# Attention products made tile by tile, and the first four units interleaved

**Profiler page.** How to read it: one execution, slowest core, us unless ns; L and a number is a source line. 1 busy time by engine, 2 the same in 40 slices (tenths; PEclk the granted TensorE clock), 3 DMA queues, 4 the chain that set the end, 5 groups by cost and what they waited for, 6 DMA issues and landing times.

```text
span 1049.1 us, 19735 instructions
## 1 busy us (share of the span) xinstructions
PE 978.8 (93%) x7702; PEld 840.9 (80%) x7702; DVE 719.9 (69%) x1644; ACT 431.4 (41%) x926; POOL 226.8 (22%) x349
## 2 busy tenths in 40 slices
PE   5658999999998899999989998999999999899998
PEld 2125666666657899999989997999999999788887
DVE  7956788787878797896955757877878778521210
ACT  6846777777774121111125652223242333321220
POOL 0004665556468011121010031111211110000000
PEclk9878999999999899999999999999999999899999
DMA  7850643646223013021142311412123117434221
GB/s 225 250 170 2 195 140 93 197 127 198 82 84 113 2 66 127 21 91 41 41 148 93 102 42 43 139 46 87 68 64 126 46 53 231 164 137 148 93 91 40
DMA packets 79933, 110.82 MB, mean 106 GB/s; under 512 B 8928, under 2 KB 50528, under 8 KB 79840
## 3 DMA queue, kind: packets, MB, share of 16 engines
q1 hardware_dynamic: 79840, 109.56, 32.4%
HBM read 67.97 MB, written 41.56 MB: 104 GB/s over the span
## 4 chain that ended last, share of the span: by engine, by line
PE 77%; DVE 12%; issue 2%; POOL 1%; DMA 1%; ACT 1%; SPq 0%; DVEq 0%; POOLq 0%; ACTq 0%
PE bank L1475 42%; PE bank L1511 14%; PE at_score L598 9%; PE bank L1494 6%; PE at_out L614 5%; DVE at_prob L461 3%; DVE at_prob_rem L461 2%; PE at_turn_lower L568 1%; DVE t_lo L791 1%; DVE u_r L1227 1%; DVE u_lo L898 1%; DMA h_raw<-scratch_h 1%; DMA ai_bias<-scratch_bias 0%; DVE at_pt L483 0%; DVE u_w L1208 0%
## 5 line engine op out<-in xcount | busy, mean ns | idle before, releaser
L1475 PE MATMUL bank<-t_hi,u_hi 128*128 128x288 f32 x1176 | 351.1, 299 | 11.7 <-DVE t_lo L791 5.6
L1475 PE MATMUL bank<-t_hi,u_lo 128*128 128x288 f32 x1176 | 349.0, 297 | 0.0
L1475 PE MATMUL bank<-t_lo,u_hi 128*128 128x288 f32 x1176 | 347.8, 296 | 0.0
L1475 PEld LDWEIGHTS bank<-t_hi,u_hi 128*128 128x128 f32 x1176 | 222.3, 189 | 14.0 <-DVE t_lo L791 6.3
L1475 PEld LDWEIGHTS bank<-t_lo,u_hi 128*128 128x128 f32 x1176 | 223.4, 190 | 0.0
L1475 PEld LDWEIGHTS bank<-t_hi,u_lo 128*128 128x128 f32 x1176 | 222.8, 189 | 0.0
L1341 ACT COPY u_p<-bank 128x288 f32<-128x288 f32 x84 | 33.3, 397 | 279.2 <-PE bank L1475 279.2
L598 PE MATMUL at_score<-ai_qkv 64*128 64x288 f32 x640 | 104.5, 446 | 22.6 <-DVE at_low L461 16.4
L461 DVE CUSTOM_DVE_ANT_0 at_prob<-at_score,ai_bias 128x576 f32<-128x576 f32 x128 | 91.8, 755 | 41.7 <-PE at_score L598 41.6
L598 PEld LDWEIGHTS at_score<-ai_qkv 64*128 64x128 f32 x640 | 59.0, 194 | 69.0 <-DVE at_low L461 47.4
L437 POOL TENSOR_SCALAR at_prob<-at_prob,at_rinv 128x576 f32<-128x576 f32 x128 | 94.2, 749 | 83.5 <-DVE at_rinv L471 83.4
(11 more groups left out here) (100 smaller groups left out, 1635.6 us busy)
## 6 DMA issues: line engine op xcount, KB each, us to landing
ai_qkv<-in_qkv SPq DMA_DIRECT2D x16, 928.0 KB, 5.4
scratch_g<-u_r SPq DMA_DIRECT2D x24, 576.0 KB, 2.9
g_raw<-scratch_g SPq DMA_DIRECT2D x9, 1536.0 KB, 6.7
scratch_bias<-bias_out SPq DMA_DIRECT2D x36, 295.5 KB, 3.3
scratch_h<-u_r SPq DMA_DIRECT2D x12, 576.0 KB, 2.9
h_raw<-scratch_h SPq DMA_DIRECT2D x8, 864.0 KB, 4.5
ai_bias<-scratch_bias SPq DMA_DIRECT2D x16, 288.0 KB, 4.0
u_raw<-in_moe_w SPq DMA_DIRECT2D x36, 128.0 KB, 3.2
```

The costliest lines, as they stand in the source:

```text
L1475: last = nc.tensor.matmul(to, w[:, weight, kt], t[c][:, act, kt], start=(kt == 0 and s == 0), stop=(kt == 1 and s == 2))
```

**Old kernel.**

| what | value |
|---|---|
| median of 3 runs | 1052.75 us (1048.51 to 1053.44) |
| the profiled execution | 1050.91 us, its span 1049.1 us |
| TensorE, VectorE, ScalarE, GpSimd busy | 978.8, 719.9, 431.4, 226.8 us |
| position bias | to about 62 us |
| attention | 66 to about 318 us |
| attention in 100 to 150 us | TensorE 48.16, VectorE 39.90, ScalarE 36.26, GpSimd 29.53 us busy |
| one load of a unit's q, k and v | 928.0 KB, 5.4 us to landing |
| one store of the position bias | 295.5 KB, 3.3 us |
| granted TensorE clock, 60 to 100 us and 100 to 150 us | 0.74 and 1.00 |

**Task.**

```python
# B, H, S, D = 4, 8, 576, 64; q, k, v are float32
rel = pos[:, None] - pos[None, :]
x = (np.log1p(np.abs(rel)) / np.log1p(np.maximum(pos[:, None], 1)))[..., None]
bias = np.maximum(x @ w1 + b1, 0) @ w2               # S x S x H, 32 hidden
scores = q @ k.T / np.sqrt(D) + bias
attn = np.exp(scores - scores.max(-1))
attn = attn / (attn.sum(-1) + 1e-09)
x = (attn @ v)                                       # laid out as 2304 x 512
h = np.maximum(np.maximum(x @ m1, x @ m2), x @ m3)   # 512 -> 768
x = h @ m_out                                        # 768 -> 512
gate = 1 / (1 + np.exp(-(x @ w_gate)))               # 512 -> 1536
out = (gate * (x @ w_val)) @ w2_out                  # 1536 -> 512
```

**Change tried.** The product of a tile is made as soon as the tile is turned, one step later: ten matmuls of 128 queries (64 for the short tile) into the same PSUM bank, in place of twenty of 288 queries per unit. The turned probabilities are kept for two tiles and no longer for two units. ScalarE copies each tile's output, and also the turned remainder that VectorE copied once per unit. The first four units, which share one bias, run interleaved: tile 0 of each, then tile 1 of each, and so on; the other twelve run as before. Five input buffers are used and not three, four output buffers and not two, and a unit's output is stored with one transfer. The first layer's weight parts are made two units later, its weights have three slots, the fourth activation chunk has a raw buffer of its own, and some loads of later weights move.

```diff
-    LOADS = 3
+    LOADS = 5
...
-    PRODUCT = {4: (0, 0, 0, 2), 0: (1, 0, 2, 5), 1: (1, 1, 0, 2), 2: (1, 1, 2, 4), 3: (1, 1, 4, 5)}
...
+    XO = 4
...
+    turned_p = [place(f"at_pt{e}", [P, 2, STEPS, P], carried.TURNED + 2 * STEPS * P * e) for e in range(2)]
+    xo = [place(f"at_xo{e}", [P, S], carried.XO + S * e) for e in range(XO)]
...
+        next_bias = (0, *range(2 * B - 1, UNITS - 1, B))
...
-        def take_r(u):
-            nc.vector.tensor_copy(turned_p[u % 2][:, 0, FULL, REM:REM + FULL * P], turn_r[:]).then_inc(taken_r, 1)
...
+                nc.scalar.copy(to[:, 0, FULL], turn_r[:, 0:P]).then_inc(taken_r, 1)
+        def take_out(s):
+            u, i = order[s]
+            n, to = (REM if i == 0 else P), (FULL * P if i == 0 else P * (i - 1))
+            act.wait_ge(summed, s + 1)
+            if of_unit(u, False) == s + 1 and u >= XO:
+                act.wait_ge(stored[u % XO], 16 * (u // XO))
+            nc.scalar.copy(xo[u % XO][:, to:to + n], outp[:, 0:n]).then_inc(out_done, 1)
...
+        for s in range(NS):
+            if s >= 2:
+                take_out(s - 2)
+            if s + 2 < NS:
+                exps(s + 2)
+            take_lower(s)
+            ahead.scalar(act, *order[s])
+            if s == NS - 2:
+                act.wait_ge(biased, 2 * NS)
+                act.wait_ge(summed, of_unit(UNITS - 3, True))
+                ahead.scalar_end(act, 0, 1)
+        take_out(NS - 2)
+        ahead.scalar_end(act, 1, 3)
+        take_out(NS - 1)
...
-        def product(u, half, k0, k1):
+        def product(s):
+            u, i = order[s]
             e = u % given.LOADS
-            if k0 == 0:
-                pe.wait_ge(taken_lower, step(u, 3 + half) + 1)
-                pe.wait_ge(taken_upper, step(u, 3 + half) + 1)
-                wait(pe, out_done, 2 * u + half)
-            if half == 0 and k1 == STEPS:
-                pe.wait_ge(taken_r, u + 1)
-            for n in range(k0, k1):
+            pe.wait_ge(taken_lower, s + 1)
+            pe.wait_ge(taken_upper, s + 1)
+            wait(pe, taken_r, full_to[s + 1])
+            wait(pe, out_done, s)
+            for n in range(STEPS):
                 for a in range(2):
-                    at = REM * (1 - a) + HALF * half
+                    own = slice(REM * a, REM * a + REM) if i == 0 else slice(0, P)
                     keys = FULL if n == FULL else n + a * STEPS
-                    last = nc.tensor.matmul(outp[D * a:D * a + D, 0:HALF], v[e][:, 2 * FULL + a if n == FULL else FULL * a + n],
-                                            blocks(turned_p[u % 2])[:, keys, at:at + HALF], start=(n == 0), stop=(n == FULL))
-            if k1 == STEPS:
-                last.then_inc(summed, 1)
+                    last = nc.tensor.matmul(outp[D * a:D * a + D, 0:own.stop - own.start],
+                                            v[e][:, 2 * FULL + a if n == FULL else FULL * a + n],
+                                            blocks(turned_p[s % 2])[:, keys, own], start=(n == 0), stop=(n == FULL))
+            last.then_inc(summed, 1)
         pe.wait_ge(given.id_loaded, 16)
         pe.wait_ge(padded, 2)
-        for i in range(LEAD):
-            scores(0, i)
-        for u in range(UNITS):
-            for i in range(TILES):
-                if later(u, i, LEAD):
-                    scores(*later(u, i, LEAD))
-                turn_tile(u, i)
-                back, half, k0, k1 = PRODUCT[i]
-                if u - back >= 0:
-                    product(u - back, half, k0, k1)
-        for i in range(TILES - 1):
-            _, half, k0, k1 = PRODUCT[i]
-            product(LAST, half, k0, k1)
-    return Stage(sync, gpsimd, vector, scalar, tensor), AttentionEnd(UNITS, TILES, biased, taken_lower, taken_upper, taken_r, summed, out_done)
+        for s in range(LEAD):
+            scores(s)
+        for s in range(NS):
+            if s + LEAD < NS:
+                scores(s + LEAD)
+            turn_tile(s)
+            if s:
+                product(s - 1)
+        product(NS - 1)
...
+    QKV = (12608, 0, 1856, 3712, 10752)
...
+    X_RAW = (27024, 0, 27024, 44560)
+    SLOTS = ((37392, 39184), (40976, 42768), (44560, 46352))
...
-        if u in (2, 4) and i < 4:
-            self.up.weight_sum(pool, u // 2 - 1, i)
+        if u in (4, 6) and i < 4:
+            self.up.weight_sum(pool, u // 2 - 2, i)
...
-        if u in (3, 5) and i < 4:
-            self.up.weight_high(act, u // 2 - 1, i)
+        if u in (5, 7) and i < 4:
+            self.up.weight_high(act, u // 2 - 2, i)
...
-        if u in (4, 6) and i < 4:
-            self.up.weight_low(dve, u // 2 - 2, i)
+        if u in (6, 8) and i < 4:
+            self.up.weight_low(dve, u // 2 - 3, i)
...
-                sp.wait_ge(acts.lo_done[3], 6)
-                for f in range(4):
-                    load_dn(f)
             if i == up.N - 2:
-                up.raw_free(sp, up.N)
-                for f in (4, 5):
+                sp.wait_ge(up.prod, up.prod_of(up.last_set(up.N - 3), 6))
+                for f in range(KF):
...
+        pool.wait_ge(acts.lo_done[3], acts.STEPS)
...
-        x_raw = [carried.place(f"x_raw{c}", [P, DM // P, carried.CHUNK], carried.X_RAW[c % 2]) for c in range(chunks)]
...
+        x_raw = [carried.place(f"x_raw{c}", [P, DM // P, carried.CHUNK], carried.X_RAW[c]) for c in range(chunks)]
         x_loaded = [carried.space.sem(f"x_loaded{c}") for c in range(chunks)]
         ahead = Ahead(nc, carried, acts, up, x_raw, x_loaded, x_dram)
-        first, ended = attention(nc, early, B, H, S, D, x_dram, ahead)
+        order = [(u, i) for i in range(early.TILES) for u in range(B)]
+        order += [(u, i) for u in range(B, B * H // 2) for i in range(early.TILES)]
```

More of the change, by code:

```diff
@@ L317, in last_bias, with attention @@
         self.load_bias(sp, 0, self.TILES - 1)
-def attention(nc, given, B, H, S, D, x_dram, ahead):
+def attention(nc, given, order, B, H, S, D, x_dram, ahead):
     FULL, REM, TILES = given.FULL, given.REM, given.TILES
@@ L367, in attention @@
     out_done = sem("out_done")
[L368 to L389, removed]
+    stored = carried.x_stored
@@ L391, in blocks, with heads, probs, column @@
+    def heads(s):
+        return range(1) if order[s][1] == 0 else range(2)
+    rows_to = [0]
+    for s in range(NS):
+        rows_to.append(rows_to[-1] + len(heads(s)))
+    full_to = [rows_to[s] - s for s in range(NS + 1)]
+    def probs(s, a):
+        u, i = order[s]
+        return prob_rem[:, u % 4, REM:REM + S] if i == 0 else prob[:, full_to[s] % FULL, a]
+    def column(s, a):
+        return 2 * (s % RING) + a
     def blocks(t):
         return t.rearrange("p a n c -> p (a n) c")
-    def step(u, i):
-        return TILES * u + i
@@ L397, in later, with of_unit @@
-    def later(u, i, by):
-        u, i = divmod(step(u, i) + by, TILES)
-        return (u, i) if u < UNITS else None
-    def sync(sp):
[L402 to L409, removed]
+    def of_unit(u, last):
+        own = [s for s in range(NS) if order[s][0] == u]
+        return (own[-1] if last else own[0]) + 1
@@ L411, in sync, with of_tile, store @@
+    def of_tile(pair, i):
+        return [s for s in range(NS) if order[s][1] == i and order[s][0] // B == pair][-1] + 1
+    def store(sp, u):
+        pair, b = u // B, u % B
+        sp.wait_ge(out_done, of_unit(u, True))
+        sp.dma_start(x_dram[pair * P:pair * P + P, b * S:b * S + S], xo[u % XO][:]).then_inc(stored[u % XO], 16)
+    def sync(sp):
         given.last_bias(sp, S * H // P)
+        next_bias = (0, *range(2 * B - 1, UNITS - 1, B))
         for u in range(UNITS):
-            if u % B == B - 1 and u < LAST:
+            if u in next_bias:
@@ L422, in sync, with add_eps @@
             if u:
-                store(u - 1)
+                store(sp, u - 1)
             ahead.sync(sp, u)
-        store(LAST)
+        store(sp, UNITS - 1)
     def gpsimd(pool):
-        def add_eps(u, i):
-            own = slice(row(i, 0), row(i, heads(i)[-1]) + 1)
-            pool.wait_ge(exped, count(u, i, heads(i)[-1]))
+        def add_eps(s):
+            own = slice(column(s, 0), column(s, heads(s)[-1]) + 1)
+            pool.wait_ge(exped, rows_to[s + 1])
             nc.gpsimd.tensor_scalar(total_e[:, own], total[:, own], EPS, 1.0, ALU.add, ALU.mult).then_inc(eps_done, 1)
[L433 to L437, removed]
-                                        ALU.mult, ALU.mult).then_inc(normed, 1)
@@ L440, in gpsimd, with norm @@
[L440 to L444, removed]
-        for u in range(UNITS):
-            for i in range(TILES):
[L447 to L451, removed]
+        def norm(s):
+            pool.wait_ge(inverted, s + 1)
+            for a in heads(s):
+                pr = probs(s, a)
+                nc.gpsimd.tensor_scalar(pr, pr, rinv[:, column(s, a):column(s, a) + 1], 1.0,
+                                        ALU.mult, ALU.mult).then_inc(normed, 1)
@@ L453, in vector, with bias_and_min @@
```

(123 more changed lines are left out.)

187 lines of the change are left out of this document (78 added, 109 removed).

**Estimate beforehand.** Steady attention was taken as bound by two loops of about 2.9 us per step, TensorE's own work and the score buffers. The sum 1052.75 + 7.5 + 3 - 3 gave about 1060 us, range 1046 to 1074.

**After the run.** The kernel now needs 0.54% less time.

The changed kernel took 1045.49 us (median of 7 runs, 1043.8 to 1048.04) against 1052.22 us for the kernel before in the same comparison. The ratio is 0.9946, with a 95% interval of 0.9926 to 0.9966: faster by a little over half a per cent, where 1060 us was forecast. The profiled execution has a span of 1043.4 us (before: 1049.1 us).

A forecast was written before the change was run, and what follows sets the result against it.

The forecast's parts named there:

- Narrow products cost TensorE 7.5 us: Steady attention: 50 narrower matmuls per unit instead of 20 make a unit about 15.3 us, +0.5 us, times 16, +7 to +8 us.
- The score buffers' loop as a floor of 2.9 us: Steady attention: the score buffers' loop, 1.26 + 0.76 + 0.67 us with hand-overs, keeps the short tile's step at 2.9 us.
- The start costs 3 us: Start: five input loads instead of three put 1.9 MB ahead of the first bias stores, 8 us of queue; taken as +3 us.
- The move to the first layer saves 3 us: Move to first layer: fourth chunk's own raw buffer lets 3.4 us activation waits go; with the third weight slot, -3 us.
- Interleaving removes hardly any wait: Start of attention: interleaving the first four units removes hardly any wait; no term for it in the sum.
- The strongest way to the other side: Whole kernel: narrow products overlap as well as wide, even steps remove TensorE's idle time, earlier chunks save 6 us; about 1046 us.
- narrow products nearly as cheap as wide ones: Attention, first reason for 1046 us: narrow products overlap as well as the wide ones, 1.1 us per tile.
- Even steps: Attention, second reason for 1046 us: the even steps remove the rest of TensorE's idle time; no separate size given.
- the 6 us from earlier chunks: Third reason for 1046 us: the earlier chunks save 6 us.

**Why the prediction was wrong.**

**The main cause of the measured outcome.** There is no single one: the loss of 7.5 us that was forecast for narrow products did not exist, and three gains of 2 to 3 us each outweigh two costs of about 2 us. The products made tile by tile, alone in the kernel before, gave 1048.21 us beside 1050.88 us (-2.7 us). The new memory map lets the layers' matmuls run 0.6 to 0.9% faster: weights moved by 16 words in the kernel before gave 1048.77 us beside 1051.11 us (-2.3 us), and weights moved back in the changed kernel gave 1048.49 us (+2.2 us on 1046.33 us, from another comparison). One weight block of the down-projection is split earlier: split late again, the changed kernel took 1049.02 us (+2.7 us on the same 1046.33 us). Against them stand the two early input loads (+2.0 us: 1046.33 us against 1044.36 us with them held back) and the interleaving (1043.96 us without it); both costs are likely and not certain, as their intervals overlap those of the changed kernel. The sum, -2.7 - 2.3 - 2.7 + 2.0 + about 1.5 = -4.2 us, is near the -4.6 us that the changed kernel gave when it was timed again (1046.33 us beside 1050.88 us); the first timing gave -6.7 us. Each term is uncertain by one to two us, so that the sum comes so near is partly luck. In the traces the largest single piece is the down-projection, 3.9 us shorter.

**Narrow products cost TensorE 7.5 us: wrong, and the step that turned the sign.** It was assumed that 0.02 us of each 0.14 us record is fixed, so that a full tile's 20 records take 1.3 to 1.45 us and a full step 3.05 to 3.15 us. They take 1.24 us, and the steps of steady attention went from 2.98 to 2.97 us on average. A fixed part exists, but it belongs to a group of records and not to each: before, a group of 8 records took 1.12 us and one of 12 took 1.60 us, so a record of 288 columns costs 0.12 us and a group about 0.16 us, which is 0.02 us for each of 8 records. Both kernels have five groups per unit. Within a group a record takes 0.121 us at 288 columns, 0.0546 us at 128 and 0.0292 us at 64. The difference of the first two is 0.417 ns per column, which leaves 1.2 ns fixed at 128 columns and 2.5 ns at 64. The Trainium skill (TensorE: Matmul & The Clock Gate, "Wait — 56ns, not 53.3ns?") gives a fixed cost of about 2.5 ns per matmul at the full clock. The trace agrees in size, with its 1.2 and 2.5 ns. All products together were busy 94.8 us before and 98.1 us now; these 3.3 us cost nearly nothing, as TensorE's waiting for the score buffers fell by as much, from 16.4 to 13.2 us.

**The score buffers' loop as a floor of 2.9 us: right, and it held before as well.** The forecast counted five steps of 2.9 us as 14.8 us, which would be 14.5 us; measured were 14.9 us before and 14.8 us now. Even shares of the products did not shorten the steady steps by more than 0.02 us: in 98 to 285 us TensorE waited 6.0 us for the score buffers before, and 5.9 us with the tile products alone. Over all of attention this waiting fell from 16.4 to 12.5 us, but mostly in the first 30 us, which did not become shorter by it.

**The products' end: not in the forecast, and the larger part of what tile products bring.** Before, TensorE reached the first layer 6.2 us after the last turning; now it is 2.9 us, as the products of two tiles stand there and no longer those of a whole unit. With the tile products alone the first layer began 3.9 us earlier, 3.3 us of them from this end, and the down-projection 2.1 us earlier: GpSimd's sums for the first layer's activations end last there. With the products made two steps later again the changed kernel took 1048.02 us, 1.7 to 2.5 us more.

**The start costs 3 us: right in mechanism, probably too large.** Two more loads ahead of the bias stores took 1.1 us of VectorE's work out of 10 to 20 us, and the scores began 1.1 us later (up to 2.4 us in other traces); held back, the kernel gained 2.0 us. A second part was not in the forecast: the first eight steps of attention take 30.1 us in place of 28.6, with a granted clock of 0.51 in 80 to 90 us in place of 0.74. They take 28.9 us with the two loads held back (clock 0.69) and 28.9 us without the interleaving (clock 0.60). From trace to trace this varies too: 28.6 to 29.6 us in three traces with three loads, 29.7 to 30.1 us in four with five loads and the interleaving. What ties either of them to the clock is open.

**The move to the first layer saves 3 us: wrong.** The wait for activation parts stayed at 3.4 us, the same two waits with 2.3 us as the longest, in the changed kernel and also with the tile products alone, where the buffers are those of before. In the chain GpSimd's sums and the splits on ScalarE and VectorE stand ahead of it, and not a load into the raw buffer. The first layer starts only 0.8 us earlier, and its fifth set of products (42 matmuls a set) ends 0.9 us later than before.

**Interleaving removes hardly any wait: right, but it is probably not free.** Without it the scores' part of attention is 1.6 us shorter.

**What was left out: everything behind the first layer.** The diff moved the sixth block's split ahead of the last results and moved nearly every buffer, and the forecast priced neither. The split stood on the chain that releases the down-projection: TensorE's wait there fell from 2.7 to 1.3 us, and its clock held at 1.00 where it had fallen to 0.87. The strongest way to the other side, which the forecast had set beside its own, gave 1046 us and came near the measured time mostly by luck. Of its three reasons one was real, narrow products nearly as cheap as wide ones. Even steps removed little of TensorE's steady waiting, and the 6 us from earlier chunks did not come.

**What to carry to other kernels.**

Before a fixed cost per matmul is assumed, compare two groups of the same matmuls of different lengths in the trace: here what looked like 0.02 us per record was the cost of a group. Look also at what stands behind the last item of a pipeline: the shorter end was worth more here than evener steps, as the steps were bound by a second loop of almost the same length. Read a diff to its end: a weight block split one place earlier and buffers that stand elsewhere were each worth about as much as the change in its title.

**What the runs showed of the hardware.**

The layers' float32r matmuls (288 columns) had a pace that depends on where the two operands stand in SBUF relative to each other: 5.60 us per 42 matmuls when the buffers' word addresses had the same remainder by 64 (both 0), 5.59 us when both were 16, and 5.55 us when they were 0 and 16. Over the 84 sets of both layers 0.035 us per set, the mean difference of the changed kernel, is 2.9 us, an estimate. Only the remainders 0 and 16 were seen, and what in the memory causes it is open. In the second layer of the kernel before with moved weights, the two weight slots differ in this remainder, and the sets changed between 5.60 and 5.55 us with them. The Trainium skill (SBUF — State Buffer, "SBUF: two separate sides") has TensorE's port wait on no other engine. No run here tests that; the pace moved where only addresses were changed.

The clock after one and the same pause is not fixed. Ahead of the down-projection a wait of 2.7 us went with 0.84 in 530 to 540 us in the kernel with the late split, with 0.85 in that window with the tile products alone, with 0.96 and 0.87 in 530 to 540 and 540 to 550 us in the kernel before, and with no fall at all in the kernel before with moved weights:

```profile
530.00:540.00 10.00, 7.31 (x55) 7.11 (x55) 7.92 (x18) 2.16 (x4) 0.00 (x0) 1.00 0.43 140
540.00:550.00 10.00, 10.00 (x78) 10.00 (x77) 2.10 (x3) 3.16 (x7) 2.86 (x4) 1.00 0.50 147
```

So the wait of 1.4 us more is a sure part of the late split's cost, and the clock's part comes and goes. After the wait of 1.3 us, in the changed kernel and in every variant with the early split, the clock stayed at 1.00.
